# Top-k attention with a routed MLP: two halving maxima moved ahead of the smaller halves' last MAX8, and a pair's merge moved into the next pair

### Which function is being tuned?

```
scores = q @ k.T / 8                       # 4 batches x 8 heads, 576 tokens, 64 features
kth    = 32nd largest score of each row
attn   = softmax(scores where scores >= kth, else -1e9)
x      = attn @ v, heads side by side      # 2304 x 512
out    = for each token the two best of 8 experts: w * (relu(x @ w1[e]) @ w2[e])
```

### Which lines change?

Nothing is computed otherwise, and no instruction is added or removed. At the end of a pair the two folds of the next pair now stand in front of the last two MAX8 of the smaller halves. The merge of a pair is no longer done at its end: the pick stands behind the first replacement of the next pair's first lane, the kth reduction behind that of its second lane. The two first MAX8 of the next pair follow each other. Only the very last pair merges at its own end.

```diff
...
                 dve.wait_ge(folded, g + 1)
                 nc.vector.max(top[:, s % BODY, 0:8], fold[:, s % FRING, 0, :]).then_inc(max_ready, 1)
+            def merge(pair):
+                c = pair % QT
+                for a in range(2):
+                    dve.wait_ge(low_chain[a], LOW_STEPS * (pair + 1))
+                    dve.wait_ge(chain[a], STEPS * (pair + 1))
+                nc.vector.tensor_tensor(pick[:, :, :], top[:, 2 * c:2 * c + 2, TOP_K - 1:TOP_K - LOW_K - 2:-1], low[:, :, :],
+                                        ALU.min).then_inc(pick_ready, 1)
+            def reduce(pair):
+                c = pair % QT
+                dve.wait_ge(pick_ready, pair + 1)
+                nc.vector.tensor_reduce(kth[:, 2 * c:2 * c + 2, :].rearrange("p s o -> p (s o)"), pick[:, :, :], AX.X,
+                                        ALU.max).then_inc(kth_ready, 2)
             def body(i, first, last):
                 for c in range(QT):
...
                                 dve.wait_ge(max_ready, g + 1)
                             nc.vector.match_replace(work[:, a, :], top[:, s, 8 * n:8 * n + 8],
                                                     work[:, a, :] if n else fold[:, s % FRING, 0, :], LOWEST).then_inc(chain[a], 1)
+                            if n == 0 and not (first and c == 0):
+                                (merge, reduce)[a](QT * i + c - 1)
                         for g, s, a in lanes:
                             if n == 1:
...
                             dve.wait_ge(chain[a], done + 2 * n + 1)
                             nc.vector.max(top[:, s, 8 * n + 8:8 * n + 16], work[:, a, :]).then_inc(chain[a], 1)
-                    for g, s, a in lanes:
-                        dve.wait_ge(low_chain[a], low_done + 2)
-                        nc.vector.max(low[:, a, 9:17], fold[:, s % FRING, 1, :]).then_inc(low_chain[a], 1)
                     more = not (last and c == QT - 1)
                     if more:
                         for g, s, a in lanes:
                             fold_max(g + 2, s + 2)
-                    for a in range(2):
-                        dve.wait_ge(low_chain[a], low_done + LOW_STEPS)
-                        dve.wait_ge(chain[a], done + STEPS)
-                    nc.vector.tensor_tensor(pick[:, :, :], top[:, 2 * c:2 * c + 2, TOP_K - 1:TOP_K - LOW_K - 2:-1], low[:, :, :],
-                                            ALU.min).then_inc(pick_ready, 1)
+                    for g, s, a in lanes:
+                        dve.wait_ge(low_chain[a], low_done + 2)
+                        nc.vector.max(low[:, a, 9:17], fold[:, s % FRING, 1, :]).then_inc(low_chain[a], 1)
                     if more:
-                        first_eight(lanes[0][0] + 2, lanes[0][1] + 2)
-                    dve.wait_ge(pick_ready, QT * i + c + 1)
-                    nc.vector.tensor_reduce(kth[:, 2 * c:2 * c + 2, :].rearrange("p s o -> p (s o)"), pick[:, :, :], AX.X,
-                                            ALU.max).then_inc(kth_ready, 2)
-                    if more:
-                        first_eight(lanes[1][0] + 2, lanes[1][1] + 2)
+                        for g, s, a in lanes:
+                            first_eight(g + 2, s + 2)
+                    else:
+                        merge(QT * i + c)
+                        reduce(QT * i + c)
                     if last and c == QT - 1:
                         for g, s, a in lanes:
```

### What did one profiled run look like?

One profiled execution on the slowest core, in us unless ns is written; L12 is line 12 of the kernel. 1 busy time (PEld: TensorE's weight loads), 2 busy tenths in 40 slices (PEclk: granted clock), 3 DMA queues, 4 the chain that ended last, 5 costly groups with the idle time before them and its releaser, 6 DMA issues.

```text
span 1247.9 us, 22973 instructions
## 1 busy us (share of the span) xinstructions
PE 1080.8 (87%) x6629; PEld 909.8 (73%) x6630; DVE 868.1 (70%) x2640; ACT 681.3 (55%) x1391; POOL 547.6 (44%) x608
## 2 busy tenths in 40 slices
PE   5777777788887887888875799999999999999997
PEld 3666666667766776666764688888888888888886
DVE  6999999999999999999996741525242424242121
ACT  4777778777877777778876042424242424332221
POOL 6555465555545454556540312425252525252221
PEclk9988999999888998999998699999999999999999
DMA  6702202221122102220100442424242525221210
GB/s 191 233 10 59 57 6 53 58 58 27 33 58 58 53 6 58 58 59 13 47 20 10 148 163 101 158 97 157 94 163 86 166 84 180 69 67 55 64 55 1
DMA packets 78831, 97.80 MB, mean 78 GB/s; under 512 B 48607, under 2 KB 48607, under 8 KB 78754
## 3 DMA queue, kind: packets, MB, share of 16 engines
q1 hardware_dynamic: 68114, 66.12, 17.6%
q0 software_dynamic: 10320, 30.16, 7.4%
q10 hardware_dynamic: 320, 0.59, 0.2%
HBM read 79.80 MB, written 20.71 MB: 81 GB/s over the span
## 4 chain that ended last, share of the span: by engine, by line
DVE 47%; PE 45%; issue 5%; ACT 1%; POOL 1%; DMA 1%; DVEq 0%; SPq 0%; POOLq 0%; ACTq 0%
PE ps_h L1212 19%; PE ps_o L1238 19%; DVE work L789 14%; DVE top L803 12%; DVE fold L798 5%; DVE low L795 4%; DVE low L807 4%; PE ps_s L1223 3%; DVE fold L767 3%; DVE top L773 2%; DVE pick L816 2%; PE ps_x L1195 2%; DVE kth L822 1%; PE ps_o L1146 1%; PE ps_p L1247 0%
## 5 line engine op out<-in xcount | busy, mean ns | idle before, releaser
L1146 PE MATMUL ps_o<-vA,pT 128*128 128x128 f32 (+3 forms) x1600 | 227.4, 301 | 122.9 <-ACT pT L654 119.2
L1146 PEld LDWEIGHTS ps_o<-vA,pT 128*128 128x128 f32 (+3 forms) x1600 | 199.0, 195 | 152.7 <-ACT pT L654 152.6
L467 POOL TENSOR_TENSOR fold<-scores 128x288 int32<-128x288 int32 x144 | 121.5, 844 | 245.4 <-ACT scores L607 245.2
L1212 PE MATMUL ps_h<-W,xh 128*128 (+1 forms) x688 | 226.0, 400 | 1.4 <-DVE xl L978 1.4
L1238 PE MATMUL ps_o<-W,hh 128*128 x688 | 224.1, 397 | 1.2 <-DVE hl L999 1.2
L803 DVE MAX8 top<-work 128x8 f32<-128x288 f32 x432 | 173.4, 441 | 0.0
L740 ACT ACTIVATE hh<-ps_s 128x512 fp32r<-128x512 f32 x86 | 46.9, 596 | 200.4 <-PE ps_s L1223 200.4
L621 ACT ACTIVATE drop<-scores,kth 128x576 bf16<-128x576 f32 x142 | 109.3, 771 | 84.6 <-DVE kth L822 84.2
L1120 PE MATMUL ps_p<-ident,expd 128*128 128x128 f32 (+1 forms) x720 | 149.6, 294 | 3.3 <-ACT drop L621 3.3
L548 POOL DMA_INDIRECT out<-y_sb,out_rows x43 | 52.2, 1215 | 227.0 <-DVE y_sb L1014 218.3
L1212 PEld LDWEIGHTS ps_h<-W,xh 128*128 128x128 f32 x688 | 130.9, 190 | 28.4 <-DVE xl L978 1.8
(11 more groups left out here) (159 smaller groups left out, 1970.6 us busy)
## 6 DMA issues: line engine op xcount, KB each, us to landing
raw<-w SPq DMA_DIRECT2D x64, 512.0 KB, 3.8
q_raw<-q_t SPq DMA_DIRECT2D x64, 144.0 KB, 2.9
k_raw<-k_t SPq DMA_DIRECT2D x60, 144.0 KB, 2.9
out<-zeros SPq DMA_DIRECT2D x18, 256.0 KB
vA<-v SPq DMA_DIRECT2D x32, 128.0 KB, 2.6
x_dram<-o_fin SPq DMA_DIRECT2D x32, 128.0 KB, 2.1
prev<-out,out_rows POOLq DMA_INDIRECT x43, 3.5
out<-y_sb,out_rows POOLq DMA_INDIRECT x43, 2.8
```

The costliest lines, as they stand in the source:

```text
L467: nc.gpsimd.tensor_tensor(fold[:, s % FRING, 1, :].bitcast(I32), scores[:, s % RING, 0:HALF].bitcast(I32), scores[:, s % RING, HALF:S].bit ...
L1146: mm = nc.tensor.matmul(ps_o[a:z, 0:P], pT[0:rows, s % 2, c * P + a:c * P + z], vA[u][0:rows, h, c, :], start=(c == 0), stop=(c == KB))
L1212: mm = nc.tensor.matmul(ps_h[:, b, :], x[:, c, :], w, start=(c == 0 and k == 0), stop=(c == DC - 1 and k == 2))
```

### How long did it take before?

| what | before |
|---|---|
| median of three runs | 1255.4 us |
| the profiled execution: time, span | 1249.64 us, 1247.9 us |
| 9 to 636 us (attention): VectorE, TensorE, ScalarE, GpSimd busy, of 627 us | 625.3, 500.5, 475.7, 340.4 us |
| 690 to 1248 us (MLP): TensorE, VectorE busy, of 558 us | 545.1, 198.7 us |
| granted TensorE clock in these two stretches | 0.94, 0.98 |
| chain that ended last: VectorE, TensorE, issue | 47%, 45%, 5% |
| MAX8 of 288 elements (L803), MATCH_REPLACE8 (L789), mean of one | 441 ns, 437 ns |
| ScalarE's drop (L621) waiting for kth (L822) | 84.2 us in 61 waits |
| VectorE's fold (L767) waiting for score copies (L607) | 6.6 us in one wait, the first |

### Faster or slower?

New time over old: 1.0485, so slower.

The changed kernel takes 1314.8 us (1307.1 to 1322.7, five runs) beside 1252.4 us for the kernel before on the same chips: a ratio of 1.0485, 95% interval 1.0424 to 1.0546. It is some 61 us slower. The forecast was slower, by about 36 us, at 1291 us with 1312 us as the upper end.

The account below looks back on a forecast made before the run. VectorE bounds the first 660 us; the loop through ScalarE lifts a pair from 9.05 to 9.55 us, about 36 us over 72 pairs, plus a few for pick, with the TensorE-bound second half unchanged: 1291 us, range 1262 to 1312.

Parts of the forecast that it names:

- a loop through three engines: Attention half: kth, ScalarE's drop, score copy, second fold, kth; period rises from 9.05 to 9.55 us, about 36 us more.
- no gap is closed: VectorE's first 660 us: instructions already stand end to end, busy 625.3 of 627 us, so the new order gains nothing there.
- the loop's size: Over 72 pairs in the attention half: 9.55 us a pair against 9.05, about 36 us in all.
- VectorE's stretch between copy and kth: From the second fold to the end of kth on VectorE: about 3.0 us instead of 1.1.
- some of the pick's stretch would stay: Pick beside GpSimd: lost time of about 20 us, partly in today's 9.05 us; some stays, a few us more.
- the path: From a drop that waited for kth to the second score copy's end: 5.3 to 7.6 us, mean 6.5 over nine pairs.
- the forecast's own rule: Attention half, each pair: period is the larger of 8.67 us and the path plus 3.0 us; 9.55 us on average.
- The rival, a gain by hiding the pick's stretches: Attention loop: path shrinks by itself, pick loses its stretches, the loop hides; about 1240 us; chance of faster 0.12.

### Why the prediction had the sign right and the size wrong

**The main cause, as forecast: the change lengthened a loop through three engines past VectorE's own work.** VectorE's threshold kth releases ScalarE's drop; behind the drops, in program order, come two score copies; the second of these feeds VectorE's second fold, and behind that fold lies the next kth. The change moved the fold ahead and kth back, so 3.24 us of VectorE's work lie between the copy and kth where about 1.0 us did. With a path of 5.3 to 7.9 us from kth to the copy, a turn takes 8.5 to 11.1 us, while VectorE's own instructions need 8.7 to 8.9. VectorE, which never waited for scores past the start, now waits 56.6 us in 52 folds; from the first kth to the last the kernel takes 57.5 us longer, so these waits are nearly the whole loss. With the drop made to take a threshold one pair older, and all instructions kept, the waits fell to 0.2 us and the ratio from 1.0485 to 1.0275; with GpSimd's fold work cut short as well, to 0.9915.

**The forecast that no gap is closed held.** The same instructions took the same time: VectorE is busy for 870.7 us against 868.1.

**The step that failed is the loop's size: 36 us were forecast, some 58 measured from the first kth to the last.** Two of its terms were off. The first is VectorE's stretch between copy and kth, put at 3.0 us, with the merge's first instruction, the pick, at the 0.10 us of a free one. It measured 3.24 us, since the pick cost 0.28 to 0.37 us in most pairs: the score copy that releases the fold releases GpSimd's three operations on the same tiles too, and the pick runs into the last of these in nearly every pair. The forecast said that some of the pick's stretch would stay and spoke of a few us more. It had not seen that a stretch that used to fall on half of the pairs, at 0.6 us, would now fall on nearly all, and inside the loop; over the whole kernel the picks cost VectorE 27 us, hardly less than the 28 us before. With GpSimd's fold work cut to 8 columns the pick fell to 0.19 us, the way from copy to kth to 2.99 us, the forecast's 3.0, and the time by 21 us.

**The second term is the path, which was sampled, not read.** The forecast used nine pairs on end, with a mean of 6.5 us; over the whole kernel before the mean is 6.2. With the forecast's own rule (a turn is the larger of VectorE's 8.67 us and the path plus 3.0 us) and the whole trace the sum would have been 20 us, not 36; with the pick at its true cost 38 us; and with the longer path of the changed kernel, 6.5 us on average, 57 us, beside 59 us measured at the last kth. So the 36 us were partly luck: a sample too long by 0.3 us stood in for a growth that I had not forecast.

**The path has two lengths, by TensorE's clock, and the loss is almost all in one of them.** From kth to the copy the granted clock was 1.00 in 49 of 70 pairs of the kernel before, and the path 5.8 us on average; in the other 21 the clock was 0.57 to 0.78 and the path 7.2 us. No fold waited in either, since the loop then had room for both. In the changed kernel 32 pairs have the full clock, again with 5.8 us, and 38 the lower one, with 7.1 us. These 38 hold 52.1 of the 56.6 us of fold waits and take 10.4 us a pair, against 9.2 us for the others. So the path did not grow at either level; more pairs have the slow one. In the 16th pair it was 5.27 us before and 6.78 us after. TensorE in these stretches, before and then after (window, its length, busy us, granted clock, share and GB/s of the DMA):

```profile
159.50:164.80 5.30, 3.65 (x29) 1.00 0.02 5
```

```profile
169.90:176.70 6.80, 5.33 (x32) 0.75 0.01 2
```

A granted clock of 0.75 is a mix of the two levels, 2.4 and 1.2 GHz. Over the attention stretch it is 0.90 against 0.94, and TensorE waits more for ScalarE's copies (153.4 against 119.2 us).

The lower clock does not make folds wait by itself: they did not in those 21 pairs before, nor at 0.91 in the kernel whose drop takes an older threshold. And the longer loop makes them wait without a lower average: with only the merge moved back the clock was 0.94, as before, and folds waited 16 us, all in pairs with the low clock. It takes both, a loop without room and a pair with the long path. By the sums above some 20 us of the loss go with the pairs that changed level, an estimate. What put more pairs at the low level isn't settled.

**The rival, a gain by hiding the pick's stretches, did not come.** The pick's mean is 0.45 us after and 0.47 before. The path did not shrink.

**The halves do not add up.** With only the folds moved ahead the kernel took 1.0473 of the time before, for other reasons in the main: the pick stood straight behind the MAX8 that it reads (0.20 us of waiting in each of 72 pairs), met GpSimd's work in nearly every pair (0.53 us), some folds took up to 1.0 us while GpSimd worked (8 us in all), and folds waited only 16 us. With only the merge moved back it took 1.0214, by the loop: 2.48 us between copy and kth, and 16 us of fold waits.

### What carries over to other kernels?

An engine that is never idle can still sit on a loop with little slack: before you move an instruction that releases another engine later, or one that consumes its result earlier, add up the whole turn (release, the other engines' path, consumption, back to the release) and set it against the busy engine's own period, pair by pair over the whole trace. A mean hides the turns that overflow: here nearly all of the loss lies in the 38 of 70 turns with the long path. 1.2 us of delay at one end (1.5 us with the stretched pick) and 0.7 us of haste at the other, with no instruction added, cost 61 us in 72 turns. And an instruction's price at a new place is not its price at the old one: look at what the other engine does at that moment.

### What did the runs show of the hardware?

The pick, a VectorE instruction with two inputs in SBUF, was held up by GpSimd's, however short it is itself: with 34 elements a row it took 0.18 us free, 0.43 us typically in the changed kernel, and once 3.84 us, over four GpSimd instructions without a pause. VectorE's MAX8, which has one tensor input, kept its time beside it (0.44 to 0.46 us on average in all kernels). The Trainium skill, page "SBUF — State Buffer", section "Who interferes with whom", says that a VectorE instruction with two SBUF inputs contends with a GpSimd instruction that reads SBUF, that the shared port pair is an exclusive lock, and that the order of issue decides who blocks. The traces agree on who contends. How long a blocked pick stands is not told by the one instruction that it met: in the kernel whose drop takes an older threshold, nine picks got through behind the first GpSimd instruction (1.04 to 1.07 us), eleven behind the second (1.77 to 1.87 us) and the one of 3.84 us, which started 0.49 us into the first, behind the fourth. In the kernel before, a pick that started 0.2 us behind the start of a GpSimd subtraction took 0.18 us in one pair and 0.79 us in another, so the recorded starts don't tell which of the two wins.

TensorE's granted clock shows in ScalarE's turn too: from kth to the second score copy it took 5.8 us at a granted clock of 1.00 and 7.1 to 7.2 us at 0.56 to 0.78, in the kernel before and in the changed one alike.
